# Attention, MLP and mixture of experts on one core: a router tail of fewer steps, one activation table set, and a layer 2 tile split around late rows

## The chip, the cores and the metric

One core of one Trainium2 chip runs the whole program. The metric is the device time of one execution in microseconds; the number given is the median of several runs.

## What is computed

```python
def reference(q, k, v, n_sink, window, moe_*, moe2_*):
    x = attention(q, k, v)           # 2 x 8 heads, 768 x 64, keys in a window of 128 or among 4 sinks
    x = x.reshape(1536, 512)
    x = relu(x @ w_in) ** 2 @ w_out  # 512 -> 2048 -> 512
    noisy = x @ w_gate + np.log1p(np.exp(x @ w_noise)) * noise
    top2 = the two best of 8 experts by noisy; w = softmax over the two (1e-9 in the divisor)
    out[t] = sum over the two e of w[t, e] * (np.maximum(x[t] @ w1[e], 0) @ w2[e])   # 512 -> 1024 -> 512
```

All matrix products of the MLP and the experts are done to float32 accuracy as three products of rounded parts: high by high, high by low, low by high.

## The kernel before

The program has three stages. Attention runs to about 100 us. ScalarE first issues two small DMAs that fetch the two lengths (`lens_raw`, L584); DVE works out from them whether the window is short (`is_short`), and every engine branches on that. The MLP then runs over three groups of 512 tokens (the last two in a loop). For each group PE computes a hidden chunk (`layer1`, L1313) and adds its share to the output (`layer2`, L1374), 16 chunks; ACT and DVE square and split the chunk. The router of a group runs inside the next group's loop: transposes, logits, and then on ACT and DVE the noise, the two best experts and their weights. The router of the last group has no next group, so it stands in the open behind the MLP: this is the router tail.

The router of a group has four pieces, of which the tail runs each once.

- `router_one` and `router_top` (DVE, L1008 to L1042): softplus of the noise logits, from ACT's exponential and logarithm, and the one-hot rows of the best and second best expert, `oh1` and `oh2`; their sum `tmp` is the mask.
- `router_weights` (DVE, L1055 to L1061): the two shares `wa` and `wb` from ACT's exponential of the difference, and from them the eight weights and the token number behind each token's row in `x_rows`.
- `router_rank` (PE, L1399 and L1400): two small products with the mask, which count for each token how many earlier tokens of its tile chose the same expert, and how many tokens the tile gives to each.
- `router_slots` (DVE, L1075 to L1084): the running counts over the four tiles, then each token's two slots, `slots_i`, in the DRAM array `expert_rows`, where each expert has a region.

With the slots known, POOL's `scatter` issues eight indirect DMAs (L544), one for each tile and choice, that write the rows to their slots. POOL then issues the stores of results (`store`, L556) from the same queue.

The experts run as units of 416 rows, one for each expert (and more where an expert has more rows). Unit 0, expert 0, is cut up, since its first 192 rows are known before the last group is routed: SP loads them early (`load_rows(0, 0, 0, 2)`), and PE works on them between the steps of the tail. Its later rows need the last group's scatter, so SP loads row tiles 2 and 3 (`load_rows(0, 0, 2, UT)`) only when all scatters have landed. PE's order in the tail is: logits (L1512); layer 1 of the early rows (L1453), in four uses of a PSUM bank with two hidden chunks each, 24 matmuls of 192 columns a use, where the rank product stands behind the third use; layer 2 of row tile 0 (L1468, 24 matmuls of 512 columns); transposes of row tiles 2 and 3 (`input_T`, L1441); layer 2 of row tile 1; layer 1 of the late rows, and so on. DVE's order is: `router_one`, `router_top`, `router_weights`, `router_slots`, then the low halves `hT_lo` of the early uses (`hidden_lo`, L1148). The fourth use needs the bank of the first, so it waits for the first `hT_lo`. DVE's small steps each wait for the one before.

ACT holds one table set at a time; ahead of an activation that the loaded set lacks stands a load (`ACT_TABLE_LOAD`). The exponential and the logarithm of the tail (L679, L683) have one each.

## Time and profile before

| | us |
|---|---|
| median of 3 runs | 753.13 (752.94 to 756.99) |
| span of the profiled execution | 749.1 |
| PE busy in that span | 707.0 |
| DVE busy | 308.5 |
| ACT busy | 286.7 |
| POOL busy | 115.6 |

The page gives the profiled execution by its span, from the first to the last instruction, and no other time of its own; the listed runs' median lies 4.0 us above it. A row of a timeline gives the start, the duration, the engine, the line, the operation with its output and inputs, the count, and in brackets how long the engine sat idle before it and what ended that. A row of the chain gives the start, the length and what it was.

### The profile page before, as it was taken

The numbers are of one execution on the slowest core, as the hardware profiler recorded it, in microseconds if no ns is written. First come the engines' busy times: TensorE is split into PE (matmuls) and PEld (weight loads), VectorE is DVE, ScalarE is ACT, GpSimd is POOL, SyncE is SP. The second block draws the span as 40 slices with busy tenths as digits, with TensorE's granted clock in tenths as the row PEclk, the third lists the DMA queues.
The fourth block names the chain that finished last, engine by engine and source line by source line (L and its number), as shares of the span: only waits on it lengthen the run. The fifth ranks groups of instructions, "written<-read, shape, count | busy, mean of one in ns | idle before, by whom it ended". The sixth has DMA issues, their size and how long they took to land.

```text
span 749.1 us, 12401 instructions
## 1 busy us (share of the span) xinstructions
PE 707.0 (94%) x4940; PEld 626.2 (84%) x4940; DVE 308.5 (41%) x728; ACT 286.7 (38%) x557; POOL 115.6 (15%) x124
## 2 busy tenths in 40 slices
PE   4998979999999999999998799999999999999991
PEld 3887858888788887888878699999999999999981
DVE  3887743622312533125654146532535342516200
ACT  3776742512222323223432144435344443435310
POOL 4077000000000040000501302002020102021221
PEclk9999999999999999999997899999999999999996
DMA  8698439800000020005334517273645546361232
GB/s 240 223 295 286 140 103 391 290 1 0 1 1 0 2 116 0 0 0 196 143 118 169 168 18 205 95 262 56 217 91 172 144 114 204 109 208 24 27 49 29
DMA packets 39378, 91.88 MB, mean 123 GB/s; under 512 B 6680, under 2 KB 6680, under 8 KB 39320
## 3 DMA queue, kind: packets, MB, share of 16 engines
q1 hardware_dynamic: 32504, 77.42, 30.1%
q0 software_dynamic: 6528, 13.66, 9.1%
q8 instruction: 39, 0.64, 0.4%
q14 instruction: 19, 0.16, 0.1%
q10 hardware_dynamic: 288, 0.00, 0.0%
HBM read 67.03 MB, written 24.03 MB: 122 GB/s over the span
## 4 chain that ended last, share of the span: by engine, by line
PE 89%; DMA 2%; ACT 2%; issue 2%; DVE 2%; POOL 1%; ACTq 0%; SPq 0%; DVEq 0%; POOLq 0%
PE ps L1453 20%; PE ps L1374 18%; PE ps L1313 17%; PE ps L1484 15%; PE ps L1468 5%; PE ps L1253 3%; PE ps L1285 3%; PE ps L1441 2%; PE ps L1266 2%; PE ps L1496 1%; ACT s_probs L602 1%; PE ps L1267 1%; DMA lens_raw<-window 1%; PE ps L1391 1%; PE ps L1297 1%
## 5 line engine op out<-in xcount | busy, mean ns | idle before, releaser
L556 POOL DMA_INDIRECT out<-y_sb,meta_tok x32 | 51.6, 1614 | 268.1 <-ACT y_sb L755 188.9
L1148 DVE SCALAR_TENSOR_TENSOR hT_lo<-ps,hT_hi 128x416 fp32r<-128x416 f32 (+2 forms) x64 | 37.1, 590 | 135.5 <-ACT hT_hi L728 135.4
L1094 DVE TENSOR_TENSOR w_lo<-w_raw,w_hi 128x2048 fp32r<-128x2048 f32 x36 | 82.5, 2291 | 21.3 <-ACT w_hi L688 21.1
L865 DVE SCALAR_TENSOR_TENSOR g_sb<-ps,g_sb 128x512 f32<-128x512 f32 x48 | 33.2, 692 | 121.0 <-ACT g_sb L622 119.8
L622 ACT ACTIVATE g_sb<-ps 128x512 f32<-128x512 f32 x48 | 28.7, 598 | 141.5 <-PE ps L1313 141.5
L1374 PE MATMUL ps<-w_hi,gT_hi 128*128 128x512 f32 x192 | 77.6, 404 | 4.3 <-DVE gT_lo L871 4.3
L1374 PE MATMUL ps<-w_lo,gT_hi 128*128 128x512 f32 x192 | 76.8, 400 | 0.0
L1374 PE MATMUL ps<-w_hi,gT_lo 128*128 128x512 f32 x192 | 76.6, 399 | 0.0
L544 POOL DMA_INDIRECT expert_rows<-x_rows,slots_i x24 | 26.9, 1120 | 314.2 <-DVE slots_i L1084 307.8
L1484 PE MATMUL ps<-hT_hi,w_hi 128*128 128x416 f32 x192 | 69.6, 363 | 0.0
L688 ACT ACTIVATE w_hi<-w_raw 128x2048 fp32r<-128x2048 f32 x36 | 69.0, 1917 | 0.0
L1453 PE MATMUL ps<-xgT_hi,w_hi 128*128 128x416 f32 (+2 forms) x288 | 65.3, 350 | 3.5 <-DVE hT_lo L1148 3.5
L1484 PE MATMUL ps<-hT_lo,w_hi 128*128 128x416 f32 x192 | 67.5, 352 | 0.0
L1484 PE MATMUL ps<-hT_hi,w_lo 128*128 128x416 f32 x192 | 67.4, 351 | 0.0
L728 ACT ACTIVATE hT_hi<-ps 128x416 fp32r<-128x416 f32 (+2 forms) x64 | 32.5, 517 | 87.4 <-PE ps L1453 87.4
L1453 PE MATMUL ps<-xgT_lo,w_hi 128*128 128x416 f32 (+2 forms) x288 | 62.6, 340 | 0.0
L1453 PE MATMUL ps<-xgT_hi,w_lo 128*128 128x416 f32 (+2 forms) x288 | 62.3, 339 | 0.0
L1453 PEld LDWEIGHTS ps<-xgT_hi,w_hi 128*128 128x128 f32 x288 | 50.4, 196 | 4.3 <-DVE hT_lo L1148 3.6
L1313 PE MATMUL ps<-xT_hi,w_hi 128*128 (+1 forms) x192 | 53.5, 400 | 0.0
L1453 PEld LDWEIGHTS ps<-xgT_lo,w_hi 128*128 128x128 f32 x288 | 51.9, 195 | 0.4
L602 ACT ACTIVATE s_probs<-s_probs,s_min 128x208 f32<-128x208 f32 x96 | 43.8, 456 | 21.3 <-DVE s_min L855 21.3
L1453 PEld LDWEIGHTS ps<-xgT_hi,w_lo 128*128 128x128 f32 x288 | 51.6, 194 | 0.4
(173 smaller groups left out, 1230.5 us busy)
## 6 DMA issues: line engine op xcount, KB each, us to landing
w_raw<-w SPq DMA_DIRECT2D x32, 1024.0 KB, 9.7
v_sb<-v SPq DMA_DIRECT2D x8, 832.0 KB, 4.8
expert_rows<-pad_rows SPq DMA_DIRECT2D x24, 262.0 KB, 5.6
xg<-expert_rows SPq DMA_DIRECT2D x24, 212.9 KB
w_raw<-w_in SPq DMA_DIRECT2D x4, 1024.0 KB, 9.0
w_raw<-w_out SPq DMA_DIRECT2D x4, 1024.0 KB, 10.4
vt_sb<-v_tail SPq DMA_DIRECT2D x8, 480.0 KB, 7.4
k_sb<-kT SPq DMA_DIRECT2D x8, 456.0 KB, 10.1
```

The lines of the kernel that those rows point to most:

```text
L556: pool.indirect_dma_start(out=out, out_offset=bass.IndirectOffsetOnAxis(ap=meta_tok[0:rows, s, t:t + 1], axis=0), in_=y_sb[0:rows, n % 2, ...
L602: act.activation(a, a, ACT.Exp, bias=s_min[:, buf, u:u + 1], scale=-1.0, accum_out=s_sum[:, buf, u:u + 1]).then_inc(s_exp, 1)
L688: act.activation(piece(w_hi, s, i), piece(w_raw, s, i), ACT.Copy).then_inc(w_hi_done, 1)
L728: act.activation(hT_hi[:, fs[0]:fs[-1] + 1, cols], ps[:, H_BANKS[i % 3], 0:len(fs) * n].rearrange("p (f s) -> p f s", s=n), ACT.Relu).then ...
L865: dve.scalar_tensor_tensor(g_sb[:, b, :], ps[:, 4 + b, :], 0.0, g_sb[:, b, :], ALU.max, ALU.mult).then_inc(m_sq, 1)
L1094: dve.tensor_tensor(piece(w_lo, s, i), piece(w_raw, s, i), piece(w_hi, s, i).bitcast(F32), ALU.subtract).then_inc(ready, 1)
L1148: dve.scalar_tensor_tensor(hT_lo[:, fs[0]:fs[-1] + 1, cols], ps[:, H_BANKS[i % 3], 0:len(fs) * n].rearrange("p (f s) -> p f s", s=n), 0.0, ...
L1313: m = pe.matmul(ps[:, 4 + b, :], w[:, s, l1_cols(c, fl * P, P)], x[:, c, bass.ds(g * GROUP, GROUP)], start=(i == 0 and c == 0), stop=(i == ...
L1374: m = pe.matmul(ps[:, tt, :], a[:, b, tt * P:(tt + 1) * P], w[:, s, l2_cols(fl)], start=(f == 0 and i == 0), stop=(f == FC1 - 1 and i == 2))
L1453: m = pe.matmul(ps[:, H_BANKS[i % 3], at * n:(at + 1) * n], w[:, slot, l1_cols(c, f * P, P)], x[:, c, cols], start=(k == 0 and c == 0), st ...
L1468: m = pe.matmul(ps[:, Y_BANKS[t % 2], :], a[:, f, rows_of(t)], w[:, slot, l2_cols(f)], start=(f == 0 and k == 0), stop=(f == HALF_F - 1 an ...
L1484: m = pe.matmul(ps[:, Y_BANKS[c % 2], 0:UNIT], w[:, slot, at:at + P], a[:, f, :], start=(f == 0 and k == 0), stop=(f == HALF_F - 1 and k = ...
```

## The change

It has five parts.

1. ACT loads one table set that has both functions, `natural_log_exp_and_others`, as its first instruction, ahead of the two length DMAs; no other table load is left in ACT's program. DVE waits for the logarithm four steps later than before.
2. The running counts start from each expert's region offset instead of 0, so that the offset needs no add of its own; `oh1` and `oh2` lie side by side in `picks`, so that one product and one reduce with a maximum give both slots, written as integers at once. The later table code on DVE subtracts the offset again.
3. POOL computes the row weights and token numbers (`row_weights`, called at the head of `scatter`) from `wa` and `wb`. DVE signals these with `r_shares`.
4. PE's rank product of the last group stands behind two uses of layer 1 instead of three.
5. Layer 2 of row tile 1 of unit 0 is cut into two runs of 12 matmuls, one ahead of the transposes of the late rows and one behind.

The core of the diff:

```diff
+            act.preload_act_table_set("natural_log_exp_and_others")
             for i, a in enumerate((n_sink, window)):
                 act.dma_start(lens_raw[:, 2 * i:2 * i + 2], ...)
...
+            def row_weights(g):
+                wide = [P, GT, N_EXP]
+                pool.wait_ge(r_shares, g + 1)
+                pool.tensor_tensor(rt["wf"][:, :, :], rt["oh1"], wa[:, :].unsqueeze(2).to_broadcast(wide), ALU.mult).then_inc(r_rows, 1)
+                pool.tensor_tensor(rt["eq"][:, :, :], rt["oh2"], wb[:, :].unsqueeze(2).to_broadcast(wide), ALU.mult).then_inc(r_rows, 1)
+                pool.tensor_copy(x_rows[:, :, COL_TOK:COL_TOK + 1]..., tok_id[:, GT * g:GT * (g + 1)]).then_inc(r_rows, 1)
+                pool.wait_ge(r_rows, 4 * g + 3)
+                pool.tensor_tensor(x_rows[:, :, COL_W:COL_W + N_EXP], rt["wf"][:, :, :], rt["eq"][:, :, :], ALU.add).then_inc(r_rows, 1)
+                pool.wait_ge(r_rows, 4 * g + 4)
             def scatter(g):
+                row_weights(g)
                 pool.wait_ge(r_slots, g + 1)
...
-            then(dve.memset(run_count[:, 0, :], 0.0))
+            then(dve.tensor_copy(run_count[:, 0, :], region[:, :]))
...
-                dve.wait_ge(r_ln, g + 1)
                 dve.wait_ge(r_one, g + 1)
                 go(dve.tensor_scalar(R["d"], R["t"], -1.0, 1.0, ALU.add, ALU.min))
...
                 go(dve.tensor_tensor(R["du"], R["du"], R["rt"], ALU.mult))
+                dve.wait_ge(r_ln, g + 1)
                 go(dve.tensor_tensor(R["sp"], R["ln"], R["du"], ALU.add))
...
-                go(dve.tensor_tensor(wb[:, :], ex[:, :], wa[:, :], ALU.mult))
-                go(dve.tensor_tensor(rt["wf"][:, :, :], rt["oh1"][:, :, :], over_e(wa), ALU.mult))
-                go(dve.tensor_tensor(rt["eq"][:, :, :], rt["oh2"][:, :, :], over_e(wb), ALU.mult))
-                go(dve.tensor_tensor(x_rows[:, :, COL_W:COL_W + N_EXP], rt["wf"][:, :, :], rt["eq"][:, :, :], ALU.add))
-                go(dve.tensor_copy(x_rows[:, :, COL_TOK:COL_TOK + 1]..., tok_id[:, bass.ds(GT * g, GT)]))
+                dve.tensor_tensor(wb[:, :], ex[:, :], wa[:, :], ALU.mult).then_inc(r_shares, 1)
...
-                go(dve.tensor_tensor(rt["pos"][:, :, :], rt["pos"][:, :, :], over_t(region[:, :]), ALU.add))
-                for i, oh in enumerate(("oh1", "oh2")):
-                    go(dve.tensor_tensor(rt["tmp"][:, :, :], rt[oh][:, :, :], rt["pos"][:, :, :], ALU.mult))
-                    go(dve.tensor_reduce(slots_f[:, i, :], rt["tmp"][:, :, :], AX.X, ALU.add))
-                dve.tensor_copy(slots_i[:, :, :], slots_f[:, :, :]).then_inc(r_slots, 1)
+                go(dve.tensor_tensor(picked[:, :, :, :], picks[:, :, :, :],
+                                     rt["pos"][:, :, :].unsqueeze(1).to_broadcast([P, 2, GT, N_EXP]), ALU.mult))
+                dve.tensor_reduce(slots_i[:, :, :]..., picked[:, :, :, :]..., AX.X, ALU.max).then_inc(r_slots, 1)
...
-            def layer2_tile(u, slot, t, h_at):
+            def layer2_tile(u, slot, t, h_at, fs=range(HALF_F)):
...
-                for use in bank_uses(0)[0:3]:
+                for use in bank_uses(0)[0:2]:
                     layer1_use(0, 0, use)
             router_rank(GROUPS - 1)
...
-            layer1_use(0, 0, bank_uses(0)[3])
+            for use in bank_uses(0)[2:4]:
+                layer1_use(0, 0, use)
             pe.wait_ge(w2_ready, 2)
             layer2_tile(0, 0, 0, lambda f: f // 2 + 1)
+            layer2_tile(0, 0, 1, None, range(0, HALF_F // 2))
             input_T(0, 2, 64)
             input_T(0, 3, 64)
-            layer2_tile(0, 0, 1, None)
+            layer2_tile(0, 0, 1, None, range(HALF_F // 2, HALF_F))
```

On DVE, in the tail, from the shares (`r_s`, `r_wa`, `r_wb`) over the counts to the slots, the program before reads:

```order
L1055 TENSOR_SCALAR r_s<-r_ex 128x4
L1056 RECIPROCAL r_wa<-r_s 128x4
L1057 TENSOR_TENSOR r_wb<-r_ex,r_wa 128x4
L1058 TENSOR_TENSOR r_wf<-r_oh_118,r_wa 128x32
L1059 TENSOR_TENSOR r_eq<-r_oh_120,r_wb 128x32
L1060 TENSOR_TENSOR x_rows<-r_wf,r_eq 128x4x8
L1061 COPY x_rows<-tok_id 128x4
L1075 TENSOR_TENSOR run_count<-run_count,ps 128x8 x4
L1078 TENSOR_TENSOR r_pos<-run_count,ps 128x32
L1080 TENSOR_TENSOR r_pos<-r_pos,region 128x32
L1082 TENSOR_TENSOR r_tmp<-r_oh_118,r_pos 128x32
L1083 TENSOR_REDUCE slots_f<-r_tmp 128x4
```

Two more product and reduce steps and a cast to `slots_i` follow. In the changed program the same place is:

```order
L1072 TENSOR_SCALAR r_s<-r_ex 128x4
L1073 RECIPROCAL r_wa<-r_s 128x4
L1074 TENSOR_TENSOR r_wb<-r_ex,r_wa 128x4
L1088 TENSOR_TENSOR run_count<-run_count,ps 128x8 x4
L1091 TENSOR_TENSOR r_pos<-run_count,ps 128x32
L1093 TENSOR_TENSOR picked<-picks,r_pos 128x64
L1095 TENSOR_REDUCE slots_i<-picked 128x8
```

Four weight steps are gone from DVE, and three steps follow the counts instead of seven. On POOL the changed program has, ahead of each group's eight scatters (before, the scatters alone stood here):

```order
L547 TENSOR_TENSOR r_wf<-picks,r_wa 128x32
L548 TENSOR_TENSOR r_eq<-picks,r_wb 128x32
L549 COPY x_rows<-tok_id 128x4
L552 TENSOR_TENSOR x_rows<-r_wf,r_eq 128x4x8
L560 DMA expert_rows<-x_rows,slots_i 15616x524 x8
```

The four weight steps now stand in POOL's queue between the previous group's scatters and this group's. On PE, around the rank product of the last group, the changed program reads:

```order
L1465 MATMUL ps<-xgT_lo,w_hi 128x192 x4
L1465 MATMUL ps<-xgT_hi,w_lo 128x192 x4
L1528 UNCONDITIONAL_BRANCH
L1411 MATMUL ps<-r_tmp,before 128x32
L1412 MATMUL ps<-r_tmp,ones 128x32
L1534 COMPARE_AND_BRANCH
```

The rows are those of before; 12 rows of four layer 1 matmuls (two uses) stand ahead of the first branch, where 18 (three uses) stood, and 12 instead of 6 behind the part that the last branch skips. Likewise 36 matmuls of layer 2 now stand ahead of the transposes of the late rows, where 24 stood, and 12 instead of 24 behind them.

## Rows read from the trace of the kernel before

**Rows 1.** The page, busy time, share of span and instructions of each engine.

```profile
PE 707.0 (94%) x4940; PEld 626.2 (84%) x4940; DVE 308.5 (41%) x728; ACT 286.7 (38%) x557; POOL 115.6 (15%) x124
```

**Rows 2.** Busy time by stretch: its length, then busy us and count of each engine.

```profile
core 0: us, PE busy (x) PEld busy (x) DVE busy (x) ACT busy (x) POOL busy (x), PEclk, DMA share, GB/s
...
387.00:423.00 36.00, 27.77 (x182) 25.73 (x181) 13.04 (x51) 8.88 (x16) 9.31 (x9) 0.86 0.52 193
...
455.00:711.00 256.00, 256.00 (x1440) 251.36 (x1439) 104.14 (x143) 108.32 (x152) 38.23 (x24) 1.00 0.49 141
```

**Rows 3.** Timeline of PE in the tail.

```profile
401.49 0.61 PE L1453 MATMUL ps<-xgT_hi,w_hi 128*128 128x192 f32 x4
...
404.17 0.33 PE L1399 MATMUL ps<-r_tmp,before 128*128 128x32 f32 x2
...
408.18 1.17 PE L1453 MATMUL ps<-xgT_hi,w_hi 128*128 128x192 f32 x4 [3.46 <-DVE hT_lo L1148]
...
423.08 1.84 PE L1441 MATMUL ps<-ident,xg 128*128 128x128 f32 x8 [4.08 <-DMA xg<-expert_rows]
```

**Rows 4.** Chain of waits, 382 to 460 us: start, length, what.

```profile
416.64 2.88 DMA expert_rows<-x_rows,slots_i
...
420.11 2.92 DMA xg<-expert_rows
...
431.35 10.72 PE ps L1453 x96
...
442.78 5.60 PE ps L1468 x24
```

**Rows 5.** Timeline of POOL in the tail.

```profile
407.78 0.96 POOL L544 DMA_INDIRECT expert_rows<-x_rows,slots_i  x1 [35.86 <-DVE slots_i L1084]
...
420.59 1.62 POOL L556 DMA_INDIRECT out<-y_sb,meta_tok  x1 [2.98 <-ACT y_sb L739]
```

**Rows 6.** Timeline of DVE in the tail.

```profile
396.40 0.18 DVE L1022 TENSOR_SCALAR r_d<-r_t 128x32 f32<-128x32 f32 x1 [1.36 <-ACT r_ln L679]
...
400.68 0.18 DVE L1042 TENSOR_TENSOR r_tmp<-r_oh,r_oh 128x32 f32<-128x32 f32 x1
...
401.45 0.16 DVE L1057 TENSOR_TENSOR r_wb<-r_ex,r_wa 128x4 f32<-128x4 f32 x1
...
402.32 0.17 DVE L1061 COPY x_rows<-tok_id 128x4 f32<-128x4 f32 x1
405.20 0.76 DVE L1075 TENSOR_TENSOR run_count<-run_count,ps 128x8 f32<-128x8 f32 x4 [2.70 <-PE ps L1400]
405.99 0.19 DVE L1078 TENSOR_TENSOR r_pos<-run_count,ps 128x32 f32<-128x32 f32 x1
...
407.33 0.17 DVE L1084 CAST slots_i<-slots_f 128x8 uint32<-128x8 f32 x1
...
424.73 1.31 DVE L1132 TENSOR_TENSOR xgT_lo<-ps,xgT_hi 128x512 fp32r<-128x512 f32 x2 [10.22 <-ACT xgT_hi L721]
```

**Rows 7.** PE alone by stretch: length, busy, granted clock, DMA share, GB/s.

```profile
408.20:413.00 4.80, 4.80 (x23) 0.50 0.42 168
...
423.00:426.70 3.70, 3.62 (x13) 0.54 0.40 62
```

**Rows 8.** Timeline of ACT in the tail.

```profile
394.84 1.28 ACT L679 ACT_TABLE_LOAD   x1
396.14 0.23 ACT L679 ACTIVATE r_ln<-r_t 128x32 f32<-128x32 f32 x1
```

**Rows 9.** Timeline of DVE between attention and the MLP.

```profile
109.69 0.07 DVE L980 MEMSET run_count<- 128x8 f32 x1 [4.38 <-issue]
```

**Rows 10.** Chain of waits at the program's start.

```profile
1.26 6.71 DMA lens_raw<-window
```

**Rows 11.** POOL's groups by form: count, busy us, mean ns of one.

```profile
L532 POOL TENSOR_TENSOR w_lo<-w_raw,w_hi 128x512 fp32r<-128x512 f32 x16 | 20.4, 1275 | 1.3
...
L466 POOL IOTA key_t<- 128x32 f32 x1 | 0.2, 154 | 0.4 <-POOLq L1580 0.4
```

More of the change, by code:

```diff
@@ L183, in build @@
         RW = GT * N_EXP
-        names = ["u", "t", "ln", "d", "du", "rt", "sp", "nl", "eq", "score", "oh1", "nl2", "oh2", "pos", "tmp", "wf"]
+        names = ["u", "t", "ln", "d", "du", "rt", "nl", "eq", "score", "pos", "tmp", "wf"]
         rt = {n: mlp.place("r_" + n, [P, GT, N_EXP], F32) for n in names}
+        picks = mlp.place("picks", [P, 2, GT, N_EXP], F32)
+        picked = mlp.place("picked", [P, 2, GT, N_EXP], F32)
+        rt.update({"oh1": picks[:, 0, :, :], "oh2": picks[:, 1, :, :], "sp": picked[:, 0, :, :], "nl2": picked[:, 1, :, :]})
         m1, b1, m2, b2, dl, ex, s_, wa, wb = (mlp.place("r_" + n, [P, GT], F32)
                                               for n in ["m1", "b1", "m2", "b2", "dl", "ex", "s", "wa", "wb"])
-        slots_f = mlp.place("slots_f", [P, 2, GT], F32)
         slots_i = mlp.place("slots_i", [P, 2, GT], U32)
@@ L203, in build @@
         more = sums.place("more", [1, N_EXP, STEPS_MORE], F32)
-        pad_f = sums.place("pad_f", [1, N_EXP], F32)
+        sent_f = sums.place("sent_f", [1, N_EXP], F32)
         no_f = sums.place("no_f", [1, N_EXP], F32)
@@ L240, in build @@
         r_rank, r_slots, scattered = sem("r_rank"), sem("r_slots"), sem("scattered")
+        r_shares, r_rows = sem("r_shares"), sem("r_rows")
         counted, prefilled, tail_copied = sem("counted"), sem("prefilled"), sem("tail_copied")
@@ L995, in chain @@
                 dve.wait_ge(r_step, base + k)
-            N_CHAIN = 36
+            N_CHAIN = 27
             wide = [P, GT, N_EXP]
@@ L1115, in mlp_group @@
                         if f == 10:
-                            router_slots(g - 1, K_W)
+                            assert router_slots(g - 1, K_W) == N_CHAIN
                             dve.tensor_copy(routed[:, :], run_count[0:1, bass.ds(GT * g, 1), 0:1].rearrange("p a e -> p (a e)"))\
@@ L1180, in make_tables @@
             def make_tables():
-                then(dve.tensor_tensor(pad_f[:, :], run_count[0:1, TOK_TILES, :], region[0:1, :], ALU.add))
-                then(dve.tensor_copy(pad_at[:, :], pad_f[:, :]))
+                then(dve.tensor_copy(pad_at[:, :], run_count[0:1, TOK_TILES, :]))
+                then(dve.tensor_tensor(sent_f[:, :], run_count[0:1, TOK_TILES, :], region[0:1, :], ALU.subtract))
                 ct = [1, N_EXP, STEPS_MORE]
-                then(dve.tensor_tensor(more[:, :, :], run_count[0:1, TOK_TILES, :].unsqueeze(2).to_broadcast(ct),
+                then(dve.tensor_tensor(more[:, :, :], sent_f[:, :].unsqueeze(2).to_broadcast(ct),
                                        jp[:, :].unsqueeze(1).to_broadcast(ct), ALU.is_gt))
@@ L1455, in layer1_use @@
                 m.then_inc(e_l1, 1)
-            def layer2_tile(u, slot, t, h_at):
+            def layer2_tile(u, slot, t, h_at, fs=range(HALF_F)):
                 n = UT * u + t
-                if not isinstance(n, int) or n > 1:
+                if (not isinstance(n, int) or n > 1) and fs[0] == 0:
                     pe.wait_ge(e_y, n - 1)
-                for f in range(HALF_F):
+                for f in fs:
                     if h_at is not None:
@@ L1469, in layer2_tile @@
                                       start=(f == 0 and k == 0), stop=(f == HALF_F - 1 and k == 2))
-                m.then_inc(e_l2, 1)
+                if fs[-1] == HALF_F - 1:
+                    m.then_inc(e_l2, 1)
             def layer2_chunk(u, slot, c):
@@ L1525, in _ @@
                 pe.wait_ge(w1_ready, 2)
-                for use in bank_uses(0)[0:3]:
+                for use in bank_uses(0)[0:2]:
                     layer1_use(0, 0, use)
-            layer1_use(0, 0, bank_uses(0)[3])
+            for use in bank_uses(0)[2:4]:
+                layer1_use(0, 0, use)
             pe.wait_ge(w2_ready, 2)
             layer2_tile(0, 0, 0, lambda f: f // 2 + 1)
+            layer2_tile(0, 0, 1, None, range(0, HALF_F // 2))
             input_T(0, 2, 64)
             input_T(0, 3, 64)
-            layer2_tile(0, 0, 1, None)
+            layer2_tile(0, 0, 1, None, range(HALF_F // 2, HALF_F))
             pe.wait_ge(e_xT_lo, UT)
```

7 lines of the change are left out of this document (5 added, 2 removed).

## The prediction

> **What bounds the kernel now.** First the busy line of the page: TensorE (PE) works 707.0 of 749.1 us [rows 1], so only what shortens PE's work or its idle time can move the end. Then the busy time by stretch [rows 2]: from 455 to 711 us PE works 256.00 of 256.00 us, and nothing this change touches can be won there except by starting that stretch earlier; from 387 to 423 us, the router tail between the MLP and the experts, it works 27.77 of 36. Then PE's instructions in that stretch [rows 3]: it stands still for 3.46 us ahead of 408.18 (waiting for a hidden tile's low half from VectorE, DVE) and for 4.08 us ahead of 423.08, where it waits for the late rows of expert 0. Last the chain of waits [rows 4], to see which of the two counts: it runs back from 423.08 through the rows' load (landed 2.92 us after 420.11) and the last of eight scatters (landed 2.88 us after 416.64) to the scatters' start at 407.78 [rows 5], and so to the slots, which DVE wrote at 407.33 [rows 6]. From the first scatter's start to PE's start on the late rows are 423.08 − 407.78 = 15.30 us of GpSimd and DMA work that the change leaves alone. Where the slots are earlier, the late rows are earlier by as much.
>
> **The rank product two uses in.** The rank product is queued on PE behind three layer 1 uses and starts at 404.17; the third use starts at 401.49 [rows 3]. Moved ahead of it, the product starts 2.68 us earlier, if its mask is there. The mask is written at 400.68 + 0.18 = 400.86 [rows 6], already in time with the old table loads. DVE's first count step starts 405.20 − 404.17 = 1.03 us after the product [rows 3, 6], so now at 402.52. Term: **−2.68 us**.
>
> **Fewer steps to the slots.** From the count's end at 405.99 to the first scatter at 407.78 are 1.79 us: six steps of (407.33 − 405.99)/6 = 0.22 us each, and 0.45 us from the cast's start to GpSimd's [rows 5, 6]. Now: one add 0.22, one product over 64 columns instead of 32 (0.22 if small steps cost the same, 0.44 if by columns; I take 0.25, since a step over 4 columns took 0.17, hardly less), and a reduce that writes the slots itself (0.45 plus some 0.05 for 64 columns read). That is 0.97, so **−0.82 us** (−0.6 to −0.9). The region offset now sits in the counts from the start; the table code that must subtract it runs later on DVE, a few steps, while PE works on expert 0.
>
> **Late rows, together.** 2.68 + 0.82 = 3.50 us: slots at about 404.0 (402.52 + 0.79 of counts + 0.22 + 0.25 + the reduce), scatters from 404.28, the late rows usable on PE at 419.58.
>
> **PE until then.** After the product at 401.49 PE has two uses (2.68 each at the full clock), tile 0 of layer 2 (24 matmuls; such a tile takes 5.60 [rows 4]) and now 12 matmuls of tile 1 (2.80). DVE's low half of use 0 follows the slots at 404.0, when the third use is about to end, so the old 3.46 us wait shrinks to a few tenths; and with it goes the stretch at 1.2 GHz behind it (granted clock 0.50 from 408.2 to 413 [rows 7]). PE is through at about 415.8 and stands still for some 3.8 us. Anything that PE loses before that, up to 3.8 us, costs nothing: late rows decide.
>
> **Tile 1 in halves.** Ahead of the late rows PE now does 12 of tile 1's 24 matmuls that stood behind the transposes: 12 × 5.60/24 = **−2.80 us**. What is late next is layer 1 of the late rows, which wants their low halves: DVE ended these at 424.73 + 1.31 = 426.04 [rows 6], 2.96 us after the transposes' start, so now at 422.54. PE comes to them at 431.35 − 3.50 − 2.80 = 425.05 [rows 4]; they stay hidden. 
>
> **One table set.** In the tail it takes two loads away: the logarithm's lasted 1.28 us, and DVE stood 1.36 us for it [rows 6, 8]. The mask is in time either way, so this is worth nothing by itself; cover is the second use on PE. The load ahead of the MLP is hidden by DVE's 4.38 us before 109.69 [rows 9]; in the groups PE is full. The preload itself stands ahead of ScalarE's two DMAs that fetch the lengths, and the program's first chain hangs on these (6.71 us from 1.26 [rows 10]). No row shows a DMA issued behind a running ScalarE instruction. Bounds: 0, and 1.28 (one load [rows 8]). I take 0, since the DMA reads nothing that the load makes. The Trainium skill (Perfetto Trace Analysis, Per-engine timelines) says that the sequencer hands a ScalarE instruction to a wait queue and goes on decoding; by that rule the delay is nothing. The Trainium skill (ScalarE: Activation LUTs, What ACT_TABLE_LOAD costs) counts 2.66 us for a switch with its drain; by that the upper end would be 2.66, but the trace does not agree, the next ACTIVATE starts at 396.14, 0.02 us after the load's 1.28 [rows 8].
>
> **Row weights on GpSimd.** Four DVE steps go, the last ending at 402.32 + 0.17 = 402.49 [rows 6], just before the rank's result would now come (402.52): worth nothing by itself too. On GpSimd four small steps and their waits come ahead of the eight scatters. They can start when DVE has the shares (401.45 + 0.16, less the 1.3 us of the loads: 400.3) and must be done at 404.28, 4.0 us. Price of one: between 0.154 (smallest 128×32 row) and 1.275 (a tensor_tensor of 16 times the columns) [rows 11]; I take 0.25, nearer the small row, so some 1.3 us with waits, hidden. At the upper end 5.1 us, the scatters are 1.1 to 1.6 late. The Trainium skill (GPSIMD Engine Reference, 3.1 Elementwise) speaks against the move: GpSimd's tensor_tensor takes about twice DVE's time. DVE's steps here are 0.19, so by the rule an estimated 1.5 us in all, still hidden.
>
> **Sum.** −2.68 − 0.82 − 2.80 = −6.30 us on a span of 749.1 gives 742.8. The page shows no time of its own for the profiled execution; the listed median 753.13 lies 4.0 above its span, and I keep these 4.0 as they are: **746.8 us**, −0.84%. A measurement of this kernel can tell about 0.5% from no change, that is 3.8 us: below 749.4 is faster, above 756.9 slower.
>
> **Rivals.**
> - *Start.* The length DMAs wait for the table load: +1.28, 748.1. For: the load now stands ahead of them in one queue, and attention is a chain of short waits that never makes a delay good. Against: nothing ties the two. Chance 0.24.
> - *A store in the rows' way.* Tile 0's store was issued at 420.59, after the late rows' load [rows 4, 5]; now tile 0 ends near 413.0 and its store is issued right behind the scatters, ahead of the load. If the two share the DMA engines to the full, the load's 2.92 us double: up to 749.7. Against: both were in flight together already. Chance 0.08.
> - *Half of it only.* The change does not do what it says: the rank is early but the slots are not, and the half tile alone counts: 750.3. It would show as a DVE wait ahead of the counts that ends later than 402.5. Chance 0.07.
> - *Slower: GpSimd.* The weights are on the scatters' path. Lateness is four steps minus 4.0 us; from 2.6 us per step it eats the whole 6.30, and each further 1 us per step costs 4 (at 3.6: 757). For: no row shows a GpSimd step with a broadcast operand. Against: the costliest elementwise row there is 1.275 with 16 times the columns [rows 11]. Chance 0.05.
>
> **How the numbers follow.** The forecast has 0.56. Its own spread is ±1 us for the clock and some tenths for the slots; down to 745.0 if the clock's fall lies in the idle time and the steps are at their cheap end. Upward the range takes in the start case and most of the store case: 749.6. Left out are the half case, the slower case and tails, about 0.18. Faster by over 0.5%: 0.56 + 0.22 + 0.06 = 0.84. Within: the rest of start and store, the half case and a little of GpSimd, 0.12. Slower: 0.04.
>
> **What would show it.** Rank product near 401.5 and counts near 402.5; last scatter near 413.1; GpSimd's four steps done well ahead of the slots; PE idle once, 3 to 4 us, between two runs of 12 tile 1 matmuls; layer 1 of the late rows near 425 instead of 431.35. The length DMAs' start (0.8 or 2.1 us) decides the start case. Wrong it is if PE waits for the rows to 421 or later, or if a new idle stretch stands behind 425.

## The result and the profile after

| | before | changed |
|---|---|---|
| median, us (16 runs each) | 753.04 (749.28 to 756.99) | 748.22 (745.29 to 750.40) |
| ratio changed/before, 95% interval | | 0.9940 (0.9923 to 0.9957) |
| profiled execution: span, us | 749.1 | 746.1 (its own time 748.04) |

The kernel became 4.8 us faster by the medians, 4.5 by the ratio. The forecast was 746.8, the range 745.0 to 749.6: the sign and the range hold, and the gain is 1.5 us short of the forecast 6.3. First the busy line of the page of the changed kernel, which answers to [rows 1]:

```profile
PE 703.6 (94%) x4940; PEld 622.8 (83%) x4940; DVE 305.4 (41%) x704; ACT 277.2 (37%) x550; POOL 118.0 (16%) x136
```

The number of matmuls is the same; PE is busy 3.4 us less, so part of the gain is matmuls that ran at a higher clock (mean granted clock of the execution 0.982 against 0.978). DVE lost 24 instructions, ACT 7 (all table loads: 8 before, 1 now), GpSimd gained 12.

The tail starts with PE's transposes of the router's rows, at 388.22 before and 390.21 now, 1.99 us later, because the MLP started later (see the end of the next section). All times in the tail are therefore compared by their distance from that row. PE in the tail of the changed kernel, beside [rows 3]:

```profile
390.21 2.02 PE L1397 MATMUL ps<-ident,x_rows 128*128 128x128 f32 x16 [0.77 <-ACT x_rows L683]
...
401.85 0.33 PE L1411 MATMUL ps<-r_tmp,before 128*128 128x32 f32 x2
402.24 0.67 PE L1465 MATMUL ps<-xgT_hi,w_hi 128*128 128x192 f32 x4
...
421.24 1.97 PE L1453 MATMUL ps<-ident,xg 128*128 128x128 f32 x8 [5.04 <-DMA xg<-expert_rows]
...
426.86 0.60 PE L1465 MATMUL ps<-xgT_hi,w_hi 128*128 128x224 f32 x4
```

The rank product now stands ahead of the third use; the 3.46 us wait at 408.18 is gone; PE stands still once, ahead of the late rows, for 5.04 us where some 3.8 were forecast; and layer 1 of the late rows begins 426.86 − 390.21 = 36.65 us after the tail's start. The same two rows before:

```profile
388.22 2.02 PE L1385 MATMUL ps<-ident,x_rows 128*128 128x128 f32 x16 [0.77 <-ACT x_rows L666]
...
431.19 0.60 PE L1453 MATMUL ps<-xgT_hi,w_hi 128*128 128x224 f32 x4
```

Before it was 431.19 − 388.22 = 42.97 (its first matmul; the chain's 431.35 stands a few matmuls in). So the tail became 6.32 us shorter between these two executions; a second profile of the kernel before has a tail of 44.13, so its length is itself known to about 1.2 us only. DVE and GpSimd beside [rows 5, 6]:

```profile
401.34 0.18 DVE L1059 TENSOR_TENSOR r_tmp<-picks 128x32 f32<-128x32 f32 x1
...
402.44 0.75 DVE L1088 TENSOR_TENSOR run_count<-run_count,ps 128x8 f32<-128x8 f32 x4 [0.17 <-PE ps L1412]
403.22 0.19 DVE L1091 TENSOR_TENSOR r_pos<-run_count,ps 128x32 f32<-128x32 f32 x1
403.44 0.22 DVE L1093 TENSOR_TENSOR picked<-picks,r_pos 128x64 f32<-128x64 f32 x1
403.70 0.22 DVE L1095 TENSOR_REDUCE slots_i<-picked 128x8 uint32<-128x64 f32 x1
```

```profile
402.36 0.23 POOL L547 TENSOR_TENSOR r_wf<-picks,r_wa 128x32 f32<-128x32 f32 x1 [28.46 <-DVE r_wb L1074]
...
403.00 0.25 POOL L552 TENSOR_TENSOR x_rows<-r_wf,r_eq 128x32 f32<-128x32 f32 x1
404.71 1.02 POOL L560 DMA_INDIRECT expert_rows<-x_rows,slots_i  x1 [1.45 <-DVE slots_i L1095]
...
413.65 0.96 POOL L560 DMA_INDIRECT expert_rows<-x_rows,slots_i  x1 [0.30 <-issue]
415.01 1.61 POOL L572 DMA_INDIRECT out<-y_sb,meta_tok  x1 [0.41 <-issue]
```

The counts wait 0.17 us for the product where they waited 2.70 before, the slots leave the third step behind the counts, and GpSimd's four steps are done at 403.25, before the slots. Two rows are not as forecast. The first scatter starts 404.71 − 403.70 = 1.01 us after the last slot step's start (before: 0.45), and tile 0's store is issued at 415.01, right behind the last scatter. The chain of waits of the same kernel shows what that store stands in front of, beside [rows 4]:

```profile
413.65 2.90 DMA expert_rows<-x_rows,slots_i
...
416.75 0.34 SPq L413
...
417.13 4.06 DMA xg<-expert_rows
...
421.24 1.97 PE ps L1453 x8
```

The late rows' load is issued by SP at 416.75, 1.74 us behind the store's start; before, it was under way at 420.11 when the store started at 420.59 [rows 4, 5]. It takes 4.06 us where it took 2.92. Last, PE by stretch (length, busy and count, granted clock, DMA share, GB/s), first of the changed kernel, then of the kernel before over part of its own first two uses:

```profile
396.40:401.80 5.40, 5.40 (x50) 1.00 1.01 377
...
421.20:425.30 4.10, 4.06 (x14) 0.50 0.00 0
425.30:437.00 11.70, 11.70 (x99) 1.00 0.44 98
```

```profile
396.00:399.40 3.40, 3.40 (x19) 0.51 1.05 388
```

In the profiled execution of the change the clock stayed at its upper level, 2.4 GHz, in the two uses ahead of the rank product; in that of before it was at the lower one, 1.2 GHz, from the later part of the first of them into the second. Behind the 5.04 us of idle time it is at 1.2 GHz until about 425.3.

### The profile page after: what moved, and what is told of

Its sections match the earlier page's. It is cut to its first block, busy times and chain, and to the rows that moved or that the text cites. A ratio compares the mean times of both kernels' runs of the same rounds, so it can differ in the third digit from the quotient of the medians.

```text
span 746.1 us, 12364 instructions
## 1 busy us (share of the span) xinstructions
PE 703.6 (94%) x4940; PEld 622.8 (83%) x4940; DVE 305.4 (41%) x704; ACT 277.2 (37%) x550; POOL 118.0 (16%) x136
## 4 chain that ended last, share of the span: by engine, by line
PE 88%; ACT 4%; DMA 2%; issue 2%; DVE 2%; POOL 1%; SPq 0%; DVEq 0%; ACTq 0%; POOLq 0%
PE ps L1465 20%; PE ps L1386 18%; PE ps L1325 17%; PE ps L1497 15%; PE ps L1480 5%; PE ps L1297 3%; PE ps L1265 2%; ACT s_probs L619 2%; PE ps L1453 2%; PE ps L1509 1%; PE ps L1278 1%; PE ps L1279 1%; PE ps L1403 1%; PE ps L1397 1%; DMA lens_raw<-window 1%
## 5 line engine op out<-in xcount | busy, mean ns | idle before, releaser
L1465 PE MATMUL ps<-xgT_hi,w_hi 128*128 128x416 f32 (+2 forms) x288 | 63.6, 342 | 0.0
L1465 PE MATMUL ps<-xgT_lo,w_hi 128*128 128x416 f32 (+2 forms) x288 | 61.1, 334 | 0.0
L1325 PE MATMUL ps<-xT_lo,w_hi 128*128 (+1 forms) x192 | 51.8, 391 | 0.0
L1325 PE MATMUL ps<-xT_hi,w_lo 128*128 (+1 forms) x192 | 51.7, 391 | 0.0
L1465 PEld LDWEIGHTS ps<-xgT_lo,w_hi 128*128 128x128 f32 x288 | 50.4, 189 | 0.4
```

The source lines that it names most:

```text
L1325: m = pe.matmul(ps[:, 4 + b, :], w[:, s, l1_cols(c, fl * P, P)], x[:, c, bass.ds(g * GROUP, GROUP)], start=(i == 0 and c == 0), stop=(i == ...
L1465: m = pe.matmul(ps[:, H_BANKS[i % 3], at * n:(at + 1) * n], w[:, slot, l1_cols(c, f * P, P)], x[:, c, cols], start=(k == 0 and c == 0), st ...
```

## The experiments

The two theories that the runs set against each other are the prediction's steps as they stood (each moved wait is worth what its row says, and the table set, the weights and the store cost nothing) and, step by step, a rival for each. The table gives the places in the tail, in us from PE's start on the router's transposes, worked out from the starts of their rows. "Idle" is PE's wait ahead of the late rows, "tail" the first matmul of their layer 1.

| kernel | rank product | counts | first scatter | last scatter | load issued | PE on late rows (idle) | tail |
|---|---|---|---|---|---|---|---|
| before | 15.95 | 16.98 | 19.56 | 28.42 | 31.51 | 34.86 (4.08) | 42.97 |
| before, again | 15.95 | 16.99 | 19.56 | 28.42 | 31.38 | 34.92 (4.79) | 44.13 |
| changed | 11.64 | 12.23 | 14.50 | 23.44 | 26.54 | 31.03 (5.04) | 36.65 |
| changed, again | 11.64 | 12.23 | 14.50 | 23.43 | 26.40 | 31.07 (5.07) | 36.67 |
| changed, timed | 13.27 | 13.86 | 16.13 | 25.06 | 28.01 | 32.75 (5.11) | 38.57 |
| rank behind three | 14.33 | 14.91 | 17.18 | 26.11 | 29.16 | 32.95 (3.00) | 36.69 |
| tile whole behind | 13.27 | 13.86 | 16.13 | 25.06 | 28.15 | 32.81 (7.96) | 41.69 |
| weights on DVE | 13.27 | 13.93 | 15.69 | 24.55 | 27.52 | 32.63 (4.92) | 38.60 |
| tables as before | 13.27 | 13.86 | 16.13 | 25.06 | 28.07 | 32.97 (5.34) | 39.01 |
| the same, timed | 13.26 | 13.85 | 16.12 | 25.05 | 28.04 | 32.60 (4.97) | 38.75 |
| store held | 13.27 | 13.86 | 16.13 | 25.06 | 28.01 | 31.60 (3.96) | 36.67 |
| tile whole ahead | 13.27 | 13.86 | 16.13 | 25.06 | 28.03 | 32.66 (2.23) | 35.19 |
| idle filled | 13.28 | 13.86 | 16.14 | 25.07 | 28.02 | 32.71 (0.94) | 36.43 |
| held, split, filled | 11.64 | 12.23 | 14.50 | 23.40 | 26.36 | 29.75 (0.48) | 32.28 |

The same kernel has two phases: its rank product comes at 11.64 or 1.63 us later at 13.27, by the clock in the two uses ahead. Kernels are therefore compared within one phase.

**The rank product behind three uses.** One step back towards the old order.

```diff
-                for use in bank_uses(0)[0:2]:
+                for use in bank_uses(0)[0:3]:
...
-            for use in bank_uses(0)[2:4]:
+            for use in bank_uses(0)[3:4]:
```

> Undone: the rank product stands behind three layer 1 uses again; all else is the changed kernel. Measured is the tail, from PE's start on the router's transposes to its start on layer 1 of the late rows: 42.97 us before, 36.65 changed. My theory (slots decide when the late rows come, and PE has idle time to give): the product starts one use later, 2.7 us, the first scatter with it, PE's idle time ahead of the late rows grows to about 5.0 + 2.7 less nothing, and the tail is 2.7 us longer, 39.3. Rival (the tail's length is set by PE's own work, and the gain came from the half tile): the tail stays at 36.7 +- 0.5.

Its PE and its clock at the late rows:

```profile
423.90 1.09 PE L1453 MATMUL ps<-ident,xg 128*128 128x128 f32 x8 [3.00 <-DMA xg<-expert_rows]
```

```profile
420.90:423.90 3.00, 0.01 (x1) 1.00 0.94 216
423.90:427.60 3.70, 3.70 (x20) 1.00 0.24 44
```

Everything from the rank product to the last scatter is later by 2.67 to 2.69 us (14.33 against 11.64, 26.11 against 23.44), one use at the upper clock: that term is as forecast. Yet the tail ends at 36.69, where the changed kernel has 36.65: the theory's 39.3 did not come, and the rival's number did, but not for the rival's reason, since the late rows still decide. Two things gave the later start back. The load took 29.16 to 32.95 = 3.79 us instead of 4.49, with the store issued only 0.37 us ahead of it (28.79) instead of 1.74; and after 3.00 us of idle time the clock was still at 2.4 GHz, so from the late rows to their layer 1 took 3.74 us instead of 5.62. The median is 750.28, the ratio 0.9965 (0.9943 to 0.9986): its interval overlaps the changed kernel's. So neither the tail nor the time shows a gain of the earlier place taken by itself.

**Tile 1 whole behind the late rows.** The half in front goes back.

```diff
-            layer2_tile(0, 0, 1, None, range(0, HALF_F // 2))
...
-            layer2_tile(0, 0, 1, None, range(HALF_F // 2, HALF_F))
+            layer2_tile(0, 0, 1, None)
```

> Undone: tile 1 of layer 2 stands whole behind the transposes of the late rows. My theory: scatters and the late rows come at the same time as in the changed kernel (31.0 us after the router's transposes start, +- 0.5), PE's idle time ahead of them grows from 5.0 to 7.8 us, and the tail is 2.8 us longer, 39.4. Rival (12 matmuls behind a stall at 1.2 GHz cost more than 2.8, because the lower clock lasts as long as the work behind it): tail longer by 4 us or more, 40.7. Rival (the late rows' low halves decide): no change, 36.7.

```profile
425.88 1.97 PE L1453 MATMUL ps<-ident,xg 128*128 128x128 f32 x8 [7.96 <-DMA xg<-expert_rows]
...
434.76 0.60 PE L1465 MATMUL ps<-xgT_hi,w_hi 128*128 128x224 f32 x4
```

In these rows of its PE the idle time grows by 7.96 − 5.11 = 2.85 us, the 12 matmuls, and the tail by 41.69 − 38.57 = 3.12 in the same phase. The median is 752.10, the ratio 0.9989 (0.9972 to 1.0006), no difference from the kernel before that can be measured. Of the parts undone here the half tile is the only one without which no gain over the kernel before is measured.

**The row weights on DVE.** GpSimd's four steps return to DVE.

```diff
-                row_weights(g)
...
+                go(dve.tensor_tensor(rt["wf"][:, :, :], rt["oh1"], over_e(wa), ALU.mult))
+                go(dve.tensor_tensor(rt["eq"][:, :, :], rt["oh2"], over_e(wb), ALU.mult))
+                go(dve.tensor_tensor(x_rows[:, :, COL_W:COL_W + N_EXP], rt["wf"][:, :, :], rt["eq"][:, :, :], ALU.add))
+                go(dve.tensor_copy(x_rows[:, :, COL_TOK:COL_TOK + 1].rearrange("p t a -> p (t a)"), tok_id[:, bass.ds(GT * g, GT)]))
```

> Undone: the row weights and the token numbers are made on DVE again, ahead of the counts; GpSimd only scatters. In the changed kernel DVE's shares ended at 402.27 and its counts began at 402.44, 0.59 after the rank product's start, so four more steps of 0.22 now stand in the way: counts 0.7 to 0.9 later where PE's clock stays up ahead of the rank product, 0 where it falls there and makes the product late. Against that GpSimd's first scatter came 1.01 us after the start of DVE's last slot step, where it was 0.45 before. Theory A (the weight steps on GpSimd cost the scatter 0.5 us, because the queue must first get through them): that lag is back at 0.45 to 0.5, and the tail is only 0.2 to 0.4 longer. Theory B (the lag belongs to the new slot step): it stays at 1.0, and the tail is 0.7 to 0.9 longer.

Its last slot step and its first scatter:

```profile
403.97 0.22 DVE L1098 TENSOR_REDUCE slots_i<-picked 128x8 uint32<-128x64 f32 x1
```

```profile
404.46 0.96 POOL L559 DMA_INDIRECT expert_rows<-x_rows,slots_i  x1 [32.00 <-DVE slots_i L1098]
```

The scatter follows the step's start after 0.49 us again, not 1.01: the four steps on GpSimd's own queue ahead of the scatters make the first of them start half a microsecond later, though they were done before the slots came. How long before makes no difference. In the tails of the change and its variants GpSimd stood still 1.44 to 4.13 us between its last step and the first scatter, and the lag was 1.00 or 1.01 each time; for the second group of tokens, inside the MLP, the changed kernel has

```profile
360.10 0.22 DVE L1095 TENSOR_REDUCE slots_i<-picked 128x8 uint32<-128x64 f32 x1
```

```profile
361.10 1.02 POOL L560 DMA_INDIRECT expert_rows<-x_rows,slots_i  x1 [11.38 <-DVE slots_i L1095]
```

so 1.00 us again after 11.38 us of standing still, where the kernel before has 0.45 for that group (359.41 − 358.96). What in the queue makes the difference is not shown. From the counts to the first scatter are now 15.69 − 13.93 = 1.76 us, 0.82 less than the 2.58 of before, which is the forecast's term for the fewer steps. The tail (38.60 against 38.57) and the median (749.08, ratio 0.9946, 0.9923 to 0.9969) do not tell the two kernels apart; in the tail the load, longer in this execution (5.11 us from issue to PE), took most of the gain back.

**The table sets as before.** The preload is left out, and the loads return to their old places; DVE's later wait for the logarithm stays. The same kernel was timed a second time.

```diff
-            act.preload_act_table_set("natural_log_exp_and_others")
```

> Undone: the preload of the one table set; the loads stand where they stood before, the logarithm's in the open, 1.28 us. My prediction called this worth nothing by itself, since the mask was ready at 400.86 and the product started at 401.49. In the changed kernel's profile the clock did not fall in the first two uses, and the product started 0.33 us after its mask. Theory A (prediction): no change, tail 36.7 +- 0.3, where the clock falls in the first two uses. Theory B: where the clock stays up there, the mask comes 1.3 later than the two uses allow, and the slots and the tail are 0.9 to 1.3 us later. At the program's start: the length DMAs are issued at 0.8 us with and without the load ahead of them, so attention starts within 0.3 us of the changed kernel's.

> The changed kernel with the table loads of before once more. Its one profile had the mask only 0.34 us later than with the preload, since DVE now waits for the logarithm four steps later, and yet its median was 1.9 us above the changed kernel's. Theory A (the table loads cost 0 to 0.35 us in the tail and nothing elsewhere): within 0.6 us of the changed kernel's median in this call. Theory B (they cost something outside the tail, in the loops or ahead of the MLP): 1.3 to 2 us above it again.

ScalarE at the start of the changed kernel (ACTq is its DMA queue), and then of this one the row in which its first load stands and DVE's wait for the logarithm:

```profile
0.80 1.28 ACT L599 ACT_TABLE_LOAD   x1 [0.80 <-PEq L1595]
0.83 0.41 ACTq L601 DMA_DIRECT2D lens_raw<-n_sink  x1
```

```profile
10.14 1.28 ACT L618 ACT_TABLE_LOAD   x1 [10.14 <-DVEq L851]
```

```profile
395.52 0.19 DVE L1042 TENSOR_TENSOR picked<-r_ln,r_du 128x32 f32<-128x32 f32 x1 [0.38 <-ACT r_ln L695]
```

With the old loads DVE waits 0.38 us for the logarithm, not 1.36 [rows 6], because the step that needs it now stands later in DVE's order; the mask is written at 11.65 instead of 11.31 (before: 12.64), in us from the tail's start. In both profiles the rank product stood at 13.27 or 13.26, so nothing waited for the mask. Where the product stands at 11.64 the old loads would make it up to 0.34 later, and the loads together with the order of before at least 1.0; these are estimates from the places of the mask, and no run shows either. The medians fall on both sides: 750.12, 1.9 above the changed kernel's first timing, and 748.76 in the second timing, 1.5 below the changed kernel's 750.30 beside it, which is the number of neither theory. No worth of the one table set is measured. The start rival is refuted by the rows of ScalarE: the first length DMA is issued at 0.83, 0.03 us after the load's start, while the load runs until 2.08, and DVE's last step on the lengths (`is_short`) starts at 9.08 with the preload and without it. The Trainium skill (Perfetto Trace Analysis, Per-engine timelines) has the sequencer hand the instruction on and go on decoding; these rows agree.

**The store held.** Tile 0's store waits on GpSimd until the late rows are in.

```diff
+                    if n == 0:
+                        pool.wait_ge(xg_in, 64)
```

> Added to the changed kernel: GpSimd holds the first store, tile 0's, until the late rows have landed. So far the time from the late rows' load issue on SP to PE's start on them was 3.35 us before the change, where the store came 0.9 us behind the load, and 4.49, 4.66, 4.90, 5.11 in four profiles with the store's start ahead of the load's by 1.4 to 2.2 us. My theory (the store takes the load's share of the DMA engines): 3.3 to 3.5 us again, the rows 1.1 to 1.6 earlier, and the median 1.0 to 1.5 below the changed kernel's 748.2. Rival (the load just varies, or waits for the scatters' tail): 4.5 to 5.1 as before, no change of the median.

Its store, and its chain at the late rows:

```profile
420.83 1.61 POOL L572 DMA_INDIRECT out<-y_sb,meta_tok  x1 [6.45 <-DMA xg<-expert_rows]
```

```profile
413.42 2.75 DMA expert_rows<-x_rows,slots_i
...
416.75 3.17 DMA xg<-expert_rows
419.96 1.97 PE ps L1455 x8
```

The load takes 3.17 us; the timed repeat of the changed kernel, in the same phase, shows the same three pieces with the store ahead:

```profile
414.95 2.75 DMA expert_rows<-x_rows,slots_i
...
418.29 4.31 DMA xg<-expert_rows
422.64 1.97 PE ps L1453 x8
```

So the store costs the load 4.31 − 3.17 = 1.14 us, and PE is on the late rows 32.75 − 31.60 = 1.15 us earlier without it. The tail ends 1.90 earlier, at 36.67: the shorter idle time (3.96) also left less work at the lower clock behind it (5.07 us from the rows to layer 1 instead of 5.82). Median 746.62, ratio 0.9907 (0.9880 to 0.9934), which overlaps the change's interval at its upper end. Over all kernels the load, from its issue to PE, takes 4.49 to 5.11 us where the store is issued 1.0 to 1.7 us ahead of it (the rows do not bear out the 1.4 to 2.2 of the expectation), and 3.35 to 3.79 where it is issued 0.4 us ahead, later, or held.

**Tile 1 whole ahead of the late rows.** All 24 matmuls fill the wait.

```diff
-            layer2_tile(0, 0, 1, None, range(0, HALF_F // 2))
+            layer2_tile(0, 0, 1, None)
...
-            layer2_tile(0, 0, 1, None, range(HALF_F // 2, HALF_F))
```

> Changed: all 24 matmuls of tile 1 ahead of the transposes of the late rows, none behind. My theory (PE has some 5 us to give ahead of the late rows): the rows come when they did, PE's idle time ahead of them falls from 5.0 to about 2.2 us, and layer 1 of the late rows starts when their low halves are there, 2.9 to 3.2 us after the transposes' start instead of 5.6 to 6.0. Where the clock still falls, layer 1 pays about 1 us of that back. Median 1 to 2.5 us below the changed kernel's. Rival (the low halves and the clock eat it, the half split was needed as cover): within 0.5 us of the changed kernel.

```profile
422.31 1.09 PE L1453 MATMUL ps<-ident,xg 128*128 128x128 f32 x8 [2.23 <-DMA xg<-expert_rows]
...
424.84 1.20 PE L1465 MATMUL ps<-xgT_hi,w_hi 128*128 128x224 f32 x4 [1.44 <-DVE xgT_lo L1144]
```

```profile
424.80:428.00 3.20, 3.16 (x15) 0.50 0.59 150
428.00:431.00 3.00, 3.00 (x19) 0.64 0.92 205
```

Layer 1 of the late rows starts 3.38 us earlier than in the changed kernel of the same phase (35.19 against 38.57), but it now waits 1.44 us for the low halves that the second half tile had covered, and the clock falls there: from its start to unit 1's layer 1 take 25.98 us where 23.3 are usual. Of the gain 2.65 is given back one stage later. The median is 749.27, the ratio 0.9942 (0.9924 to 0.9961), not to be told from the change: the theory's gain of 1 to 2.5 us did not come, and no difference is measured between the tile in halves and whole in front.

**The idle time filled.** Eighteen matmuls, whose result nothing reads, stand behind the first half tile.

```diff
+            for _ in range(18):
+                pe.matmul(ps[:, 7, :], hT_hi[:, 0, rows_of(0)], w_hi[:, 0, l2_cols(0)], start=True, stop=True)
```

> Added: 18 matmuls of 512 columns into an unused PSUM bank, 4.2 us of work that nothing reads, behind the first half of tile 1, so that PE is busy while it waits for the late rows. Theory (part of the tail is the lower clock behind the wait): PE's idle time falls from 5.0 to under 1 us, the granted clock stays at 1.0, and from PE's start on the late rows to layer 1 it is 0.9 + 2.8 = 3.7 us as where the rank product stood three uses in, instead of 5.6 to 6.0; median 1.5 to 2.3 us below the changed kernel's. Rival (that stretch is set by the transposes and low halves, not by the clock): 5.6 again, no change; if the filling runs past the rows' arrival, slower by the excess.

```profile
419.61 1.09 PE L1453 MATMUL ps<-ident,xg 128*128 128x128 f32 x8 [0.94 <-DMA xg<-expert_rows]
...
423.33 0.60 PE L1465 MATMUL ps<-xgT_hi,w_hi 128*128 128x224 f32 x4
```

```profile
419.60:423.40 3.80, 3.79 (x21) 1.00 0.04 8
```

The late rows come at the same time (32.71 against 32.75), but the clock stays at 2.4 GHz and layer 1 follows after 3.72 us instead of 5.82. So the fall of the clock behind the idle time costs 2.1 us against that profile; the six profiles with 4.9 to 5.3 us of idle time ahead of half a tile have 5.60 to 6.15 us there, which makes it 1.9 to 2.4. The median is 745.57, the ratio 0.9902 (0.9875 to 0.9929), which overlaps the change's interval only at its upper end.

**The version put together.** Store held, six inner blocks of tile 1 (18 of its matmuls) ahead, eight filling matmuls, the rest behind.

```diff
-            layer2_tile(0, 0, 1, None, range(0, HALF_F // 2))
+            layer2_tile(0, 0, 1, None, range(0, 6))
+            for _ in range(8):
+                pe.matmul(ps[:, 7, :], hT_hi[:, 0, rows_of(0)], w_hi[:, 0, l2_cols(0)], start=True, stop=True)
...
-            layer2_tile(0, 0, 1, None, range(HALF_F // 2, HALF_F))
+            layer2_tile(0, 0, 1, None, range(6, HALF_F))
```

> All three together: the store held, 18 matmuls of tile 1 ahead of the late rows' transposes and 6 behind, and 8 filling matmuls (1.9 us) behind the 18. If the three costs are what I think: rows 1.1 to 1.6 us earlier, PE idle under 1 us ahead of them, layer 1 of the late rows 2.3 us behind the transposes' start, so the tail 32.2 to 34 us against 36.65 to 39.0 of the changed kernel's family, and a median near 744. If the costs overlap (the same idle time counted twice): 746 to 747.

```profile
416.98 2.96 DMA xg<-expert_rows
419.99 1.09 PE ps L1455 x8
...
422.52 10.98 PE ps L1467 x96
```

In this chain the load is 2.96 us, close to the 2.92 before the change, PE stands still 0.48 us, and layer 1 follows the rows after 2.53. The tail is 32.28, 4.37 less than the changed kernel in the same phase. The median is **744.14** (742.40 to 745.27), the ratio 0.9880 (0.9859 to 0.9902), an interval wholly below the change's: it beats both kernels.

**Both kernels once more, and the change timed again.**

> The kernel before, profiled once more, to see which figures of its first profile hold. My theory (the tail is fixed by its own order; attention and the last stores vary from run to run): tail from the router's transposes to layer 1 of the late rows 42.97 us +- 1.8 (one fall of the clock more or less), load to PE 3.3 to 3.8 us, rank product to counts 1.03, last slot step to first scatter 0.45; but MLP start anywhere from 100.3 to 106.3 us and the last store 25 to 27.5 us behind the last unit's layer 2. Rival (the changed kernel's attention is slower by its own code): MLP start at 100.6 again.

> The changed kernel, profiled once more. My theory: rank product 11.64 us behind the router's transposes where the clock stays at its upper level in the two uses ahead of it, 13.27 where it falls; first scatter 1.0 us behind the last slot step's start; load to PE 4.5 to 5.1 us; tail 36.6 or 38.3 to 39.0. Rival (the first profile is the rule): 11.64 and 36.65 again.

> The changed kernel again, timed on the same chip as its variant with the old table loads. Theory (noise between the calls): median 748 to 749; tail 36.6 or 38.3 to 39.0.

In single runs the kernel before took 754.53 and 753.32, the changed one 749.43; in a second timing the changed one took 750.30 (12 runs, 745.80 to 752.27, ratio 0.9950, 0.9930 to 0.9971). The second profile of before repeats the first up to the last scatter, but its tail is 44.13, since from the late rows to their layer 1 it takes 9.21 us instead of 8.11: behind 4.79 us of idle time instead of 4.08 the clock stayed longer at 1.2 GHz (granted 0.50 from 424.5 to 429.0). PE by stretch in that second timing's profile, ahead of the rank product:

```profile
396.00:403.20 7.20, 7.20 (x52) 0.76 0.79 294
```

Here the clock is at 1.2 GHz for part of the two uses, and the product comes at 13.27. The upper phase was seen in 4 of the 12 profiles of the change and its variants, in neither of the two of before; what decides between them was not found.

Outside the tail nothing can be put down to the change. The MLP starts anywhere from 100.28 to 106.27 us in the changed kernels and at 100.60 and 102.44 in the two profiles of before; the time comes and goes in pieces of 1 to 2 us in attention that the chain can only call issue. This is why the two profiled spans, 749.1 and 746.1, differ by 3.0 us only: the tail is 6.32 shorter and the MLP 0.91, but the MLP starts 2.90 later and the last unit takes 1.24 longer. DVE's 4 us stall ahead of the MLP, which was to hide a table load, is still there, as [rows 9] had it:

```profile
112.45 0.17 DVE L997 COPY run_count<-region 128x8 f32<-128x8 f32 x1 [4.29 <-issue]
```

From layer 1 of the late rows to unit 1's it is 23.3 us, and from there to the last unit's layer 2 256.3 us, in nearly every profile, before and after. The last unit, from its layer 2 to its last store, took 24.95 and 25.87 before and 25.80 to 27.45 in the twelve others (mean 26.6). That may be another 1 us that the change loses; with two profiles of before it stays open.

## Why the prediction was right, and where it fell short

The forecast's tail was 42.97 − 6.30 = 36.67 us. The changed kernel showed 36.65, but that it agrees to 0.02 us is luck: the favourable phase of the clock and a shorter lag to the counts gave 1.63 and 0.44 us that were not forecast, and the load, the first scatter and the late rows' stretch took 1.96 away. In the phase that the rows of before had, it showed 38.57. Step by step, in us against the first profile of before:

| step | forecast | changed, timed (13.27) | changed (11.64) |
|---|---|---|---|
| rank product earlier | −2.68 | −2.68 | −4.31 |
| from it to the counts | 0 | −0.44 | −0.44 |
| counts to first scatter | −0.82 | −0.31 | −0.31 |
| scatters | 0 | +0.07 | +0.08 |
| last scatter to load issued | 0 | −0.14 | +0.01 |
| load issued to PE | 0 | +1.39 | +1.14 |
| late rows to layer 1 | −2.80 | −2.29 | −2.49 |
| sum | −6.30 | −4.40 | −6.32 |

- **Rank product two uses in: right.** In the phase of [rows 3, 7] it moved by the forecast 2.68 exactly, and putting it back behind the third use moved all steps by 2.67 to 2.69, up to the last scatter. What the prediction had wrong is that such a shift arrives in full at the end, because the 15.30 us from the first scatter to PE on the late rows were to stay as they are and the fall of the clock behind them was to cost the same before as after: put back, the tail was 36.69 against 36.65, since the load then took 0.70 us less and the clock, after a shorter idle time, did not fall (1.88). That the lag from the product to the counts also fell, from 1.03 to 0.59, was not forecast and is not explained.
- **Fewer steps: right in size, but not alone.** With the weights on DVE the gain is the forecast 0.82. **Row weights on GpSimd**, costed at nothing, take 0.51 of it back. The forecast priced the four steps well (0.18 to 0.25 us each, done 402.36 to 403.25, ahead of the slots); the cost is not their length but the later start of the scatter behind them. The slower-GpSimd rival is refuted. The Trainium skill (GPSIMD Engine Reference, 3.1 Elementwise) has a tensor_tensor there take 1.96 times DVE's time, measured at 2,048 columns; at 128x32 the rows show 0.23 to 0.25 against 0.19, so the ratio does not carry over to tiles this small.
- **One table set: right where the product stands at 13.27.** Nothing is measured there, and the preload does not delay the length DMAs. That the mask is in time either way was read from rows with the lower clock in the first two uses; by the estimate above the old mask, at 12.64, would be at least 1.0 us late for a product at 11.64.
- **Load of the late rows: the step that was mis-sized.** From the first scatter's start to PE on the late rows the changed kernel takes 16.53 and 16.62 us, not 15.30. The prediction left the load's 2.92 us as they were and gave the store in its way a chance of 0.08, against it that both were in flight together before. They were, but the load was issued first. With the order turned, from issue to PE takes 1.1 to 1.8 us more, about half of the rival's upper bound of 2.92; holding the store gave it back, which shows the cause. That the two share the DMA engines is the likely way, not shown.
- **Half tile: right.** Without it the tail is 3.12 longer. Against the first profile of before its gain arrives 0.3 to 0.5 short, because the forecast took the fall of the clock as costing the same as before, and it costs 1.9 to 2.4 us behind 5 us of idle time, as the filled idle time shows. Against the second profile of before (9.21 us from the late rows to layer 1) it is 0.6 to 0.8 over: the prediction's ±1 us for the clock was needed.
- **From the tail to the median.** The two phases give −4.4 and −6.3 in the tail; the ratios give −4.5 and, in the second timing, −3.8. The second timing's profile lies in the less favourable phase. What is left is some tenths to 2 us, of the order of the last unit's open microsecond and of what attention varies by; these runs do not settle it.

## What to carry over

When a chain is moved ahead of a long transfer, look at what now is issued ahead of that transfer on other queues: here a store that used to follow the load came 1.6 to 1.7 us ahead of it and took back 1.1 to 1.4 us, and one wait on GpSimd returned it. A known idle time of TensorE can cost twice, once in itself and once in the work at 1.2 GHz behind it (nothing behind 3.00 us here, some 2.1 us of a tail of 38.6 behind 5.11). Fill it with useful matmuls as far as nothing behind loses its cover, and the rest with matmuls that nothing reads, which give back the second cost alone. Judge such a change stage by stage from one fixed row, because the same kernel can stand in two phases of the clock 1.6 us apart, and its median moved by 2 us from one timing to the next. And do not add up terms as if each arrived at the end: undoing the earlier rank product moved every step up to the last scatter by 2.7 us, and the end of the tail by 0.04.

## What was not expected of the hardware

- For the second group and in the tail, the first of the eight indirect DMAs on GpSimd starts 1.00 or 1.01 us after the start of DVE's last slot step when small elementwise steps stood on that queue ahead of it, even where they ended 11.38 us earlier, and 0.45 to 0.49 where they did not.
- An idle time of 3.00 us ahead of the late rows left the granted clock at 1.00; one of 3.96 was followed by 5.07 us to layer 1, six of 4.9 to 5.3 by 5.6 to 6.2 with the clock at 0.50 at first, and 0.94 by 3.72 at 1.00.
- A late-row load behind a store issued 1.0 to 1.7 us ahead takes 4.5 to 5.1 us to reach PE; with the store issued 0.4 us ahead it takes 3.8, with it behind or held 3.4 to 3.6.
